# Attention products with the probabilities as TensorE's weights, and reordered work at three joints

**Profiler page.** The page is one execution under the profiler, slowest core; times in us unless marked ns, Lnnn a source line. Parts: engine busy times, 40 slices in busy tenths (PEclk is TensorE's granted clock), DMA queues, the critical chain, the costliest instruction groups (busy, mean ns, idle before and its releaser), DMA issues. The chain is left out here.

```text
span 812.1 us, 12021 instructions
## 1 busy us (share of the span) xinstructions
PE 792.7 (98%) x4075; PEld 644.4 (79%) x4076; DVE 569.8 (70%) x1057; ACT 340.5 (42%) x511; POOL 403.2 (50%) x299
## 2 busy tenths in 40 slices
PE   7999999999999999999999999999999999999996
PEld 7777777776777768788888888788998998998994
DVE  6676667667676677445454454489988899889884
ACT  4343434344343432234443232265654554554452
POOL 3463456556660004899998777355324223322422
PEclk9999999999999998999999999999999999999999
DMA  6433433333521023878887667360000000100101
GB/s 167 116 78 98 128 107 104 85 105 90 133 45 30 20 105 98 271 249 249 276 256 237 216 205 251 105 193 2 0 1 27 14 1 0 40 1 1 40 1 39
DMA packets 51568, 84.94 MB, mean 105 GB/s; under 512 B 17088, under 2 KB 23232, under 8 KB 51520
## 3 DMA queue, kind: packets, MB, share of 16 engines
q1 hardware_dynamic: 33184, 37.20, 15.9%
q10 hardware_dynamic: 15856, 39.00, 15.3%
q0 software_dynamic: 2480, 8.13, 2.9%
HBM read 60.51 MB, written 10.49 MB: 87 GB/s over the span
## 5 line engine op out<-in xcount | busy, mean ns | idle before, releaser
L627 POOL TENSOR_TENSOR w_lo<-stage,w_hi 128x1024 fp32r<-128x1024 f32 x71 | 169.4, 2416 | 62.1 <-ACT w_hi L821 32.4
L686 POOL TENSOR_TENSOR g_lo<-t_g,g_hi 128x384 fp32r<-128x384 f32 x64 | 69.3, 1083 | 179.5 <-ACT g_hi L860 179.5
L1365 PE MATMUL ps_o<-probs,v 128*65 128x384 f32 x384 | 139.9, 486 | 0.0
L821 ACT CAST w_hi<-stage 128x1024 fp32r<-128x1024 f32 x70 | 73.0, 1050 | 148.8 <-POOL w_lo L627 66.8
L752 ACT ACTIVATE probs<-ps_s 128x768 f32<-128x768 f32 x96 | 77.8, 810 | 121.0 <-PE ps_s L1354 121.0
L968 DVE TENSOR_REDUCE row_max<-ps_w 128x1 f32<-128x768 f32 x92 | 87.7, 955 | 42.5 <-PE ps_w L1426 42.2
L1726 PE MATMUL ps_in<-x_hi,w_hi 128*128 128x384 f32 x256 | 84.5, 338 | 1.7 <-ACT x_hi L849 1.7
L1726 PE MATMUL ps_in<-x_lo,w_hi 128*128 128x384 f32 x256 | 84.5, 338 | 0.0
L1726 PE MATMUL ps_in<-x_hi,w_lo 128*128 128x384 f32 x256 | 84.3, 337 | 0.0
L1365 PEld LDWEIGHTS ps_o<-probs,v 128*65 128x65 f32 x384 | 50.2, 137 | 38.7 <-issue 35.8
L1742 PE MATMUL ps_acc<-w_hi,g_hi 128*128 128x512 f32 x192 | 77.3, 402 | 1.2 <-ACT g_hi L860 0.7
(11 more groups left out here) (250 smaller groups left out, 1663.2 us busy)
## 6 DMA issues: line engine op xcount, KB each, us to landing
stage<-in_moe_w_dram ACTq DMA_DIRECT2D x56, 512.0 KB, 4.3
zkq<-in_kq_dram SPq DMA_DIRECT2D x16, 384.0 KB, 3.5
q<-k SPq DMA_DIRECT2D x30, 192.0 KB, 3.4
x_in<-xb SPq DMA_DIRECT2D x17, 256.0 KB, 4.0
y_rows<-y_sb SPq DMA_DIRECT2D x16, 256.5 KB, 4.5
stage<-in_moe_w_dram SPq DMA_DIRECT2D x8, 512.0 KB, 4.6
stage<-in_moe_w_in_dram ACTq DMA_DIRECT2D x8, 512.0 KB, 4.3
stage<-in_moe_w_out_dram ACTq DMA_DIRECT2D x8, 512.0 KB, 4.3
```

Of the source, the lines that this page charges most:

```text
L627: nc.gpsimd.tensor_tensor(w_lo[par][:, c, :], stage[:, c % STAGES, :], w_hi[par][:, c, :].bitcast(F32), ALU.subtract).then_inc(w_ready, 1)
L686: nc.gpsimd.tensor_tensor(g_lo[s % GATES][:], t_g[:], g_hi[s % GATES][:].bitcast(F32), ALU.subtract).then_inc(g_ready, 1)
L821: nc.scalar.copy(w_hi[par][:, c, :], stage[:, c % STAGES, :]).then_inc(w_hi_done, 1)
L1365: ins = nc.tensor.matmul(ps_o[0:D + 1, a, 0:HALF], v1[h % 3][:, j, 0:D + 1], probs[j % 2][:, a * HALF:(a + 1) * HALF], start=(j == 0), sto ...
```

**Old kernel.**

- measured time, median of 3 runs: 814.4 us (814.35 to 815.12)
- profiled execution: its time, its span: 813.86 us, 812.1 us
- mean granted TensorE clock: 0.992
- TensorE matmuls busy: 792.7 us, 98%
- weight loads busy: 644.4 us, 79%
- VectorE / ScalarE / GpSimd busy: 569.8 (70%) / 340.5 (42%) / 403.2 us (50%)
- TensorE busy from 60 to 300 us (attention): 59.87, 59.86, 59.83 and 59.69 us of each 60
- TensorE busy from 500 to 560 us (into the second MLP): 57.80 us of 60

**Reference program.**

```python
# attention: B, H, S, D = 2, 8, 768, 64; 16 clusters
q_assign = argmax(q_n @ c_n.T); k_assign = argmax(k_n @ c_n.T)
scores = where(q_assign[:, None] == k_assign[None, :], q @ k.T / sqrt(D), -1e9)
scores = scores - max(scores)
attn = exp(scores); attn = attn / (sum(attn) + 1e-9)
x = (attn @ v)                       # then laid out as 1536 x 512
# experts: E = 8, F = 1024
idx = argmax(x @ w_gate); gate = softmax(x @ w_gate)[idx]
x = gate * (relu(x @ w1[idx]) @ w2[idx])
# second MLP: 512 -> 2048 -> 512
h = x @ w_in
out = (h * tanh(log1p(exp(h)))) @ w_out
```

**Modification.** The products of all heads but the last take the probabilities as the weights and `v` as the moving operand, so the result comes with the queries on the partitions, in a bank of `ps_o` of its own for even and odd heads. The turns, the copies by ScalarE and the waits for them go for those heads; the sum of `v` over all keys (`v_sums`) goes into the same bank. Beside that, at the ramp: a subtraction of VectorE stands earlier, ScalarE's table load later, and TensorE's filler is shorter. At the router's end, VectorE computes the rows of the blocks before it splits the first turned block. At the second MLP's beginning, ScalarE makes two of the three pieces of the first `x2_hi`, VectorE the third, and one chunk of weights fewer is rounded ahead of it.

```diff
             def products(h, j):
                 pe.wait_ge(exp_done, T * h + j + 1)
                 if j == 0:
                     pe.wait_ge(v_loaded[h % 3], 16 * (h // 3 + 1))
-                    pe.wait_ge(o_saved, h)
-                for a in range(2):
-                    ins = nc.tensor.matmul(ps_o[0:D + 1, a, 0:HALF], v1[h % 3][:, j, 0:D + 1],
-                                           probs[j % 2][:, a * HALF:(a + 1) * HALF],
-                                           start=(j == 0), stop=(j == T - 1))
+                    if h == NH - 1:
+                        pe.wait_ge(out_taken, h)
+                    elif h >= 2:
+                        pe.wait_ge(out_taken, h - 1)
+                if h == NH - 1:
+                    ...
+                else:
+                    for t in range(T):
+                        ins = nc.tensor.matmul(ps_o[:, h % 2, t * (D + 2):t * (D + 2) + D + 1],
+                                               probs[j % 2][:, t * P:(t + 1) * P], v1[h % 3][:, j, 0:D + 1],
+                                               start=(j == 0 and t == 0), stop=(j == T - 1 and t == T - 1))
                 ins.then_inc(pv_done, 1)
+
+            def v_sums(h):
+
+                pe.wait_ge(vsum_done, h + 1)
+                nc.tensor.matmul(ps_o[:, h % 2, T * (D + 2):T * (D + 2) + D], ones[:], vsum[h % 2][:],
+                                 start=False, stop=False)
...
-            def out_turn(h):
-
-                pe.wait_ge(vsum_done, h + 1)
-                nc.tensor.matmul(ps_w[1][:, 1, 0:D], ones[:], vsum[h % 2][:], start=True, stop=True)
-                pe.wait_ge(o_saved, h + 1)
-                turn_out()
...
             def out_rows(h):
-                ot = ps_w[1][:, 0, 0:T * (D + 2)].rearrange("p (t d) -> p t d", t=T)
-                vs = ps_w[1][:, 1, 0:D]
+                ot = ps_o[:, h % 2, 0:T * (D + 2)].rearrange("p (t d) -> p t d", t=T)
+                vs = ps_o[:, h % 2, T * (D + 2):T * (D + 2) + D]
...
-                dve.wait_ge(out_full, h + 1)
+                dve.wait_ge(pv_done, T * (h + 1))
...
-                if i >= 1:
-                    if i == NH:
-                        second_expert(0)
-                    save_o(i - 1)
+                if i == NH:
+                    second_expert(0)
+                    save_o(NH - 1)
...
# the ramp
             nc.scalar.copy(k1[1][:], zkq[1][:]).then_inc(hi_first, 1)
-            nc.scalar.preload_act_table_set("natural_log_exp_and_others")
...
                     sim_low(i + 2)
+                if i == -2:
+                    nc.scalar.preload_act_table_set("natural_log_exp_and_others")
...
+            dve.wait_ge(zero_hi, 1)
+            nc.vector.tensor_tensor(q0[0][D:2 * D, :], zkq[0][D:2 * D, :], k1[0][D:2 * D, :].bitcast(F32),
+                                    ALU.subtract).then_inc(zero_lo, 1)
             dve.wait_ge(cen_t, 1)
...
-            keep_busy(9, ps_o[:, 0, :])
+            keep_busy(5, ps_o[:, 0, :])
...
# the second MLP's beginning
-            EARLY = KC
+            EARLY = KC - 1
...
-            for a in range(TT):
+            for a in (0, 2):
                 x2_high(0, a)
...
+            dve.wait_ge(xt_ready, total + 1)
+            dve.wait_ge(tr_done, 2)
+            nc.vector.tensor_copy(x2_hi[0][:, :, P:2 * P],
+                                  ps_turn[1][:].rearrange("p (c n) -> p c n", c=KC)).then_inc(x2h_mine, 1)
             for a in range(TT):
                 x2_low(0, a)
```

More of the change, by code:

```diff
@@ L97, in build @@
         early = sb("early", [P, 1], I32)
+        gate_now = sb("gate_now", [P, 1])
         NT = T // 2 * P
@@ L187, in build @@
         ps_y = psum(me, "ps_y", [P, 512])
-        gate_now = mb("gate_now", [P, 1])
         xt_hi = mb("xt_hi", [P, KC, P], F32R)
@@ L352, in build @@
         x2h_done = sem("x2h_done")
+        x2h_mine = sem("x2h_mine")
         x2_ready = sem("x2_ready")
@@ L542, in split @@
                 nc.gpsimd.tensor_tensor(k0[b][0:D, :], zkq[m % 2][0:D, :], k1[b][0:D, :].bitcast(F32), ALU.subtract)
+                if m == 2:
+                    pool.wait_ge(nat_m, 2)
                 nc.gpsimd.tensor_tensor(q0[b][D:2 * D, :], zkq[m % 2][D:2 * D, :], k1[b][D:2 * D, :].bitcast(F32),
@@ L556, in v_total @@
                 if h >= 2:
-                    pool.wait_ge(out_full, h - 1)
+                    pool.wait_ge(pv_done, T * (h - 1))
                 nc.gpsimd.tensor_tensor(vsum[h % 2][:], vpart2[:], vpart[:, 2, :], ALU.add).then_inc(vsum_done, 1)
@@ L720, in save_o @@
                 act.wait_ge(pv_done, T * (h + 1))
[L721 to L728, removed]
+                nc.scalar.copy(o_sb[:, 0:HALF], ps_o[0:D + 1, 0, 0:HALF]).then_inc(o_saved, 1)
+                nc.scalar.copy(o_sb[:, HALF:S], ps_o[0:D + 1, 1, 0:HALF]).then_inc(half_saved, 1)
             def sim_low(m):
@@ L838, in _ @@
                 act.dma_start(x[:, row, 0:DM + 1], y_rows[row * P:(row + 1) * P, 0:DM + 1]).then_inc(gathered[row], 16)
+            total = act.value_load(table[0:1, E:E + 1], min_val=1, max_val=BLOCKS - 2)
             high(E + 1, 1, w_out, None, range(EARLY))
-            total = act.value_load(table[0:1, E:E + 1], min_val=1, max_val=BLOCKS - 2)
             act.wait_ge(x_loaded, total * 16 + 16)
-            act.wait_ge(y_saved, total)
+            act.wait_ge(xt_ready, total + 1)
             def x2_high(n, a):
@@ L860, in g_high @@
                 nc.scalar.copy(g_hi[s % GATES][:], t_g[:]).then_inc(gh_made, 1)
-            for a in range(TT):
+            for a in (0, 2):
                 x2_high(0, a)
             nc.scalar.preload_act_table_set("natural_log_exp_and_others")
-            high(E + 1, 1, w_out, None, range(EARLY, EARLY + 2))
+            high(E + 1, 1, w_out, None, (EARLY,))
             for s in range(STEPS):
@@ L873, in _ @@
                     x2_high(n + 1, turned_at(n, f))
-                if s >= 1 and s + EARLY + 1 < CHUNKS:
-                    high(E + 1, 1, w_out, None, (s + EARLY + 1,))
+                if s + KC < CHUNKS:
+                    high(E + 1, 1, w_out, None, (s + KC,))
                 act.wait_ge(w_made, s + 1)
@@ L919, in _ @@
                                     ALU.subtract).then_inc(cen_ready, 1)
-            dve.wait_ge(zero_hi, 1)
-            nc.vector.tensor_tensor(q0[0][D:2 * D, :], zkq[0][D:2 * D, :], k1[0][D:2 * D, :].bitcast(F32),
-                                    ALU.subtract).then_inc(zero_lo, 1)
             nc.vector.tensor_tensor(k0[0][0:D, :], zkq[0][0:D, :], k1[0][0:D, :].bitcast(F32),
@@ L1056, in last_rows @@
                 ot = ps_w[1][:, 0, 0:T * (D + 2)].rearrange("p (t d) -> p t d", t=T)
-                dve.wait_ge(out_full, NH)
+                dve.wait_ge(out_full, 1)
                 nc.vector.tensor_tensor(fix[:], ot[:, :, 0:D], fix[:], ALU.add).then_inc(out_taken, 1)
@@ L1208, in _ @@
             step(nc.vector.tensor_tensor(begun[:], begun[:], mid(gap[:], COLS), ALU.mult))
+            step(nc.vector.tensor_reduce(gap_min[:], begun[:], AX.X, ALU.min))
+            step(nc.vector.tensor_tensor(row_f[:], gap_min[:], edges[:, 0:COLS], ALU.add))
+            nc.vector.tensor_scalar_min(slot_no[:], col_no[:], float(SLOTS - 1))
+            nc.vector.tensor_copy(slot_row[:], row_f[:])
+            step(nc.vector.tensor_scalar(is_early[:], row_f[:], float(TT * P), None, ALU.is_lt))
+            step(nc.vector.reduce_sum(early_f[:], is_early[:], AX.X))
+            nc.vector.tensor_scalar_max(early[:], early_f[:], float(E)).then_inc(rows_ready, 1)
             def split_psum(hi, lo, ps, chain_value, done):
@@ L1245, in _ @@
             split_x(1, 1)
[L1246 to L1252, removed]
             dve.wait_ge(gate_full, 1)
@@ L1262, in x2_low @@
             def x2_low(n, a):
-                dve.wait_ge(x2h_done, n * TT + a + 1)
+                if n > 0:
+                    dve.wait_ge(x2h_done, n * TT + a)
+                elif a == 1:
+                    dve.wait_ge(x2h_mine, 1)
+                else:
+                    dve.wait_ge(x2h_done, a // 2 + 1)
                 nc.vector.tensor_tensor(x2_lo[n % 2][:, :, a * P:(a + 1) * P],
@@ L1362, in products @@
                     pe.wait_ge(v_loaded[h % 3], 16 * (h // 3 + 1))
-                    pe.wait_ge(o_saved, h)
-                for a in range(2):
-                    ins = nc.tensor.matmul(ps_o[0:D + 1, a, 0:HALF], v1[h % 3][:, j, 0:D + 1],
-                                           probs[j % 2][:, a * HALF:(a + 1) * HALF],
-                                           start=(j == 0), stop=(j == T - 1))
+                    if h == NH - 1:
[3 more added lines that the diff above has]
+                if h == NH - 1:
+                    for a in range(2):
+                        ins = nc.tensor.matmul(ps_o[0:D + 1, a, 0:HALF], v1[h % 3][:, j, 0:D + 1],
+                                               probs[j % 2][:, a * HALF:(a + 1) * HALF],
```

(24 more changed lines are left out.)

**Outcome.** Change in run time: +17.8%.

The change made the kernel much slower: 961.1 us, median of 4 runs (956.0 to 1007.8), against 814.4 us before; ratio 1.178, 95% interval 1.174 to 1.181. The longest run also had the lowest mean clock (0.782, against 0.824 to 0.830 in the other three), and the interval leaves it out.

The account below looks back on a forecast made before the run. TensorE was taken to bound the attention stage, busy 239.3 of 240 us. The sum 814.4 - 5.2 (turns) - 1.0 (products) - 2.5 (short edits) gave about 805.7; predicted 806 us, 8 times in 10 between 799 and 815.

Parts of the forecast that it names:

- priced the new products by the logits: Attention products: twelve records per chunk priced like the logits' twelve float32 records under 128-column weights, 1.26 us, 0.105 each.
- the 1.26 to 1.30 of its sum: Attention: a chunk's new product takes about 1.26 to 1.30 us, against 1.30 us before.
- the prediction's own division: Attention products: at the old product's pace (1.30 / 4 / 384), 65 columns take 0.055 us, less than the 0.105.
- its case for a slower kernel, 862 us: Attention: 65 columns do not hide behind loads, a chunk takes 1.92 us, total about 862 us; slower given 0.14.
- 5.2 us less for the turns: Attention: turns of the result, 0.35 us per head, go for 15 heads, saving 5.2 us.
- 1.0 us less in the products: Attention: products change by nothing to 0.04 us per chunk, at most 3.6 us saved; 1.0 us entered in the sum.
- no wait of weight was touched: Attention: ScalarE's copies and the waits for them go, but they ended no TensorE wait of weight.
- 1.30 us for an old product: Attention: a key chunk's old product takes 1.30 us, from 219.11 to 220.41; six per head, 7.8 us.
- 1.5 at the ramp: Ramp: TensorE waits 1.2 us for mask rows, 0.8 us and less elsewhere; the edits were given 1.5 us.
- 1.0 at the second MLP's beginning: Second MLP's beginning: 1.7 us wait for the high parts of x, now shared by VectorE and ScalarE; given 1.0 us.
- where the prediction gave nothing: Router's end: the edit gives nothing, as VectorE only fills a wait for the turned block.

**Why the prediction was wrong.**

**The main cause.** The changed kernel took 961.1 us instead of 814.4 because TensorE's granted clock fell from 2.4 to 1.2 GHz about 109 us into it and stayed there, but for short returns, until the last head at 443 us: the mean clock was 0.824 against 0.992. What brought it down is the thin streaming. In the new form each of a chunk's twelve product records streams 65 columns under a 128-column weight load, where the old form streamed 384 columns in each of four records. With 96 columns instead of 65 (zeros added), the same loads and the same 1.26 us for a chunk, the clock held at 0.993 and the kernel took 815.5 us. Of the 146.7 us lost, 145.6 came back so. With the new products alone, without the edits at the three joints (the ramp, the router's end, the second MLP's beginning), the kernel took 964.7 us (929.1 to 995.3); with those edits alone 809.5 us.

**What set it off.** In the changed kernel's trace the clock fell right behind a product followed by the router's logits, 2.6 us of records that stream 65 and 8 columns, with TensorE never idle. In the traces with 65-column products seven of eight falls stand at such a place and the eighth one product later; three such places passed without a fall. With the logits alone widened to 64 columns the kernel took 818.9 us at the median, though four of ten runs still lost some of the clock (836.4 to 909.4 us, mean clock 0.965 to 0.877). Once down, in the changed kernel it stayed down through the ordinary order of products and scores. It came back behind three of five stretches without a product in which the turn of x, scores and maxima stand together (3.5 us, from 362.19 to 365.69), and in the last head, whose products are in the old form. Why it came back behind three and not behind the other two is not shown. With the new products alone one return held for 41 us, from 172.8 to 213.7 us. In the last head, at 443 us, the second pair of score records (L1360) takes 0.52 us again, after 0.84 at half clock:

```profile
440.27 2.76 PE L1375 MATMUL ps_o<-probs,v 128*65 128x384 f32 x4
442.83 0.53 PE L1555 MATMUL ps_w<-vsum,ones 128*128 128x64 f32 x2
443.12 0.90 PE L1357 MATMUL ps_s<-q,k 128*128 128x384 f32 x2
443.85 0.52 PE L1360 MATMUL ps_s<-q,k 80*128 80x384 f32 x2
```

The Trainium skill, in "TensorE: Matmul & The Clock Gate", section "Part 1: The HAM clock gate (the "warmup" mystery)", says that the throttle has just two levels, half and full rate (beside a limit for three or more busy cores of a die, which one core does not meet), and is set by how busy TensorE has been of late. The two levels agree with the rows (0.50 and 1.00). "Busy" has to be read with care: matmul records filled 59.74 of 60 us at half clock.

**The step that failed.** The prediction priced the new products by the logits, 0.105 us for a record with a 128-column load, taken at full clock, and took that clock for all 90 chunks. In most of attention the clock was 0.50, and a chunk took 2.42 us (120.34 to 122.76 us), not the 1.26 to 1.30 of its sum. It had a number at hand that should have raised the question: the record's time was set by the load, so the array streamed for about half of it (0.055 us by the prediction's own division). It never asked what the clock would do, and its case for a slower kernel, 862 us, rested on another mechanism, that the 65 columns would not hide behind the loads. They did hide: a chunk took 1.26 us at full clock, and 96 columns (in the kernel with the zeros) took hardly longer (1.26 us before scores, 1.31 instead of 1.28 before the turn of x).

The same page of the Trainium skill, section "LDWEIGHTS (loading the stationary operand)", gives the time of a load in ns as its number of columns divided by 1.2, so 107 ns for 128 columns. At full clock the trace agrees with that rule: 1.26 us for twelve records is 105 ns for each. At half clock it does not: the logits, which stream only 8 columns, took 2.52 us for twelve (172.54 to 175.06 us), 210 ns for each, so there the pace of such records follows the clock, and the measurement decides.

**The sum at full clock.** Even without the fall the products would not have won. Predicted: 5.2 us less for the turns, 1.0 us less in the products. Measured, as the kernel with 96-column products against the one with the edits at the joints alone: 815.5 - 809.5 = 6.0 us more. The turns did go. Two terms came against them:

- A new wait for the exponential, where the prediction had said that no wait of weight was touched. The turns and the sum of `v` had stood between the first and the second scores of a head and covered the time that ScalarE needs for the first `probs`. In the kernel with 96 columns TensorE waits for `probs` 5.5 us in 16 places, in the one with the joints alone 0.7 us in 2: 4.8 us more. TensorE's waits (line, waited for, us in total, times, longest), first with 96 columns, then with the joints alone:

```profile
PE ps_s L1361 <- ACT probs L752: 5.5, 16, 0.9
```

```profile
PE ps_s L1364 <- ACT probs L754: 0.7, 2, 0.5
```

- The products themselves. The prediction took 1.30 us for an old product, the distance to the scores behind it at one place. The old products are of two kinds: the next group starts 1.29 to 1.31 us behind a third of them and 0.99 to 1.07 us behind nearly all the others, 1.12 us on average over the first 15 heads. The new ones with 96 columns take 1.26 to 1.34 us, 1.30 on average, and the group behind them is then done sooner (scores 0.43 us instead of 0.58 before the next group). Both together, added up over the two timelines, come to 4.4 us more for 90 chunks, 0.05 us for each. It differs by place: one product with the maxima, scores and maxima behind it takes 2.74 us in the old form (65.33 to 68.07 us) and 2.84 us in the new one (63.71 to 66.55 us), while in front of the turn of x the difference is at most 0.02 us.

These terms give -5.2 + 4.8 + 4.4 = 4.0 of the 6.0 us. The remaining 2.0 us are about what stands beside the new wait: the maxima in front of the waiting scores take 0.88 us to the next group (58.50 to 59.38 us with 96 columns) instead of 0.43, so 0.45 us more in each of 14 heads for a wait that the view puts at 0.29. That the terms add up is worked out from traces; none was tried by itself.

Rows of the kernel before:

```profile
65.33 1.49 PE L1365 MATMUL ps_o<-probs,v 128*65 128x384 f32 x4
66.36 0.81 PE L1426 MATMUL ps_w<-k,q 80*128 80x384 f32 x2
...
68.07 1.45 PE L1365 MATMUL ps_o<-probs,v 128*65 128x384 f32 x4
```

Rows of the changed kernel, at full clock:

```profile
63.71 1.53 PE L1380 MATMUL ps_o<-v,probs 128*128 128x65 f32 x12
65.05 0.59 PE L1440 MATMUL ps_w<-k,q 80*128 80x384 f32 x2
...
66.55 1.45 PE L1380 MATMUL ps_o<-v,probs 128*128 128x65 f32 x12
```

**The joints.** The prediction gave them 2.5 us, 1.5 at the ramp and 1.0 at the second MLP's beginning. Alone they brought 4.7 us (814.2 to 809.5). The direction was right, but the sum was 2.2 us too small, and the largest part of the gain lies where the prediction gave nothing. In the traces the first scores come 1.0 us earlier; the experts, which follow the router's end, are 3.0 us shorter, 1.0 of it a wait for `h_sb` that is gone; and the second MLP is 0.9 us longer in spite of a first wait that is 0.9 us shorter, because its later waits for `g_hi` and `x` grew from 1.1 to 3.4 us. Which of the edits does what in the experts was not tried. That the sum for the joints had the right direction owes something to luck.

**What to carry to other kernels.**

Swapping which operand stands is priced at the clock of the kernel before, and the swap can take that clock away: when a matmul's time is set by its weight load and not by its columns, check the granted clock of the changed kernel first, above all where two such groups stand side by side. A busy share of 98% says nothing about it. If the form with the short records is wanted, widen them; here zeros that cost next to no time were worth 146 us. Wide work put between thin groups may do as well; that was not tried.

Price a group at all its places, not at one: here an old product took 1.30 us in one place and 1.00 in others. And before a short piece of work is taken out, look at what it hides: here the turns covered most of one ScalarE latency in each head, and nearly all of their 5.2 us came back as a wait of 4.8 us.

**What the runs showed of the hardware.**

- The clock fell with TensorE never idle, on records that stream few columns: at 65 columns a record and logits of 8 the mean clock was 0.782 to 0.866 in all eight runs of the two kernels that had them, at 65 with logits of 64 it was 0.965 or less in four of ten, at 96 with logits of 8 it was 0.991 to 0.994 in all ten. Outside attention every kernel has a short fall: in the kernel before it is 0.52 from 317 to 324 us, in the router's chain, where TensorE does wait.
- The same order of work can run at either clock. The changed kernel ran at full clock up to 109 us and stayed at 0.50 between 110 and 230 us; with the new products alone the clock came back at 172.8 us and held through 41 us of that work.
- 96 columns cost next to nothing more than 65 under a 128-column float32 load: 1.26 us for twelve records in both ahead of scores, and spans of 813.4 and 813.0 us for the kernels with 96-column products and with 64-column logits, both at full clock. At half clock twelve records with 65 columns took 2.42 us (120.34 to 122.76 us in the changed kernel) and twelve with 8 columns 2.52 us (172.54 to 175.06 us).
